# Output weights folded by channels, and feed-forward weights loaded in place, in a fused attention, gating and Fourier-mixing kernel

## The edit

The output weights' columns are reordered on the host; on the chip GpSimd forms sums and differences of column pairs, so that y comes out of the product already folded by channels. `cf` and its additions go, the two halves of the mixed spectrum are added without mirroring, the statistics are taken of each half, and `unfold` (VectorE) with `copy_u` (ScalarE) brings u back to plain channels, doubled, before the norm. The transform's tables are changed to match. W1 and W2 are loaded in groups of four chunks to where their low parts will stand; ScalarE makes the high parts and GpSimd the low parts. The first head's bits are written by engine copies instead of DMAs, and some loads and some products stand in another order.

```diff
@@ SyncE: heads 0 and 1, weights
-                if g % (2 * T) == 9 and 0 <= pair + 2 < NPAIR:
+                if g % (2 * T) == 9 and 0 < pair + 2 < NPAIR:
                     stack_bits(2 * (pair + 2))
-                if g % (2 * T) == 10 and 0 <= pair + 2 < NPAIR:
+                if g % (2 * T) == 10 and 0 < pair + 2 < NPAIR or g == FIRST + 4:
                     stack(2 * (pair + 2) + 1)
...
-            sp.wait_ge(g_hi_ready, 2 * CT * B)
-            sp.wait_ge(g_lo_ready, 2 * CT * B)
-            load_chunks(w_1, W1_N, stg_w, WCH, w1_loaded, w1_split)
-            sp.wait_ge(w1_split, W1_N)
-            load_chunks(w_2, W2_N, stg_w, WCH, w2_loaded, w2_split)
+            def load_group(src, dst, part, loaded, g):
+                at_ = (g * GROUP - part) * WCH
+                sp.dma_start(dst[:, at_:at_ + GROUP * WCH].rearrange("p (a x) -> p a x", a=GROUP),
+                             src[g * GROUP:(g + 1) * GROUP, :, :].rearrange("a p x -> p a x")).then_inc(loaded[g], 16)
+            sp.wait_ge(seq_done, len(SEQ))
+            for g in range(W1_FIRST // GROUP):
+                load_group(w_1, w1_raw, 0, w1_loaded, g)
+            sp.wait_ge(seq_done, len(SEQ) * B)
+            load_group(w_2, w2_raw[0], 0, w2_loaded, 0)
+            load_group(w_1, w1_raw, 0, w1_loaded, W1_FIRST // GROUP)
+            load_group(w_2, w2_raw[0], 0, w2_loaded, 1)
+            sp.wait_ge(ch_done, B * T)
+            load_group(w_2, w2_raw[1], PIECE, w2_loaded, 2)
+            load_group(w_2, w2_raw[1], PIECE, w2_loaded, 3)
@@ GpSimd: split_weights, order
-                copy(wa_hi[:, n * WA_CH:(n + 1) * WA_CH], raw).then_inc(wa_hi_done, 1)
-                pool.wait_ge(wa_hi_done, n + 1)
-                pool.tensor_tensor(wa_lo[...], raw, bits(wa_hi[...]), ALU.subtract).then_inc(wa_split, 1)
+                parts = [(raw, n * WA_CH)]
+                if n >= NH // 2:
+                    first, second = raw[:, 0:P], raw[:, P:2 * P]
+                    pool.tensor_tensor(wa_sum[:, :], first, second, ALU.add).then_inc(wa_folded, 1)
...
+                    pool.tensor_tensor(first, first, second, ALU.subtract).then_inc(wa_folded, 1)
...
+                    parts = [(first, at_), (wa_sum[:, :], at_ + CH)]
+                for src, at_ in parts:
+                    copy(wa_hi[:, at_:at_ + src.shape[1]], src).then_inc(wa_hi_done, 1)
...
-            for k in range(T):
-                lo_fold(0, k)
-            pool.wait_ge(val_done, 2 * CT * B)
-            lo_fold(1, 0)
-            lo_fold(1, 1)
-            split_w1((0, W1_EARLY // 4))
...
+            for b in range(B):
+                for k in range(T):
+                    lo_fold(b, k)
+            for chunk in range(W1_FIRST):
+                lo_w1(chunk)
+            lo_w2(0)
+            lo_w2(1)
+            for j in range(W2_N - 2):
+                if W1_FIRST + j < W1_N:
+                    lo_w1(W1_FIRST + j)
+                lo_w2(j + 2)
@@ ScalarE: first bits, weights
+                if pair == 0:
+                    act.activation(a2k[0][PEN:MX, :], hash_bits[D:D + 32, :], ACT.Copy, scale=BIG).then_inc(first_kbits, 1)
...
+            for chunk in range(3):
+                hi_w1(chunk)
+            hi_seq(1, 0)
+            hi_w1(3)
+            hi_seq(1, 1)
             deviations(0)
+            hi_zero(1)
+            hi_w1(4)
+            copy_u(0, 0)
+            hi_seq(1, 2)
...
@@ VectorE: first bits, folds, addition of the mixed spectrum, unfolding
+                if pair == 0:
+                    dve.wait_ge(bits_ready, 1)
+                    dve.tensor_copy(a2q[0][PEN:MX, :], hash_bits[0:32, :]).then_inc(first_qbits, 1)
...
-                dve.tensor_tensor(dst[:, 0:CH], up, down, ALU.add).then_inc(cf_ready, 1)
-                dve.tensor_tensor(dst[:, CH:C], up, down, ALU.subtract).then_inc(cf_ready, 1)
...
-                dve.tensor_tensor(u_lo, u_lo, cos[:, 0:C // 2 + 1], ALU.add).then_inc(u_step, 1)
-                dve.tensor_tensor(u_up, u_up, cos[:, C // 2 - 1:0:-1], ALU.add).then_inc(u_step, 1)
...
-                dve.tensor_tensor(u_sin, u_sin, sin[:, 0:C // 2], first).then_inc(u_step, 1)
-                dve.tensor_tensor(u_up, u_up, sin[:, C // 2 - 1:0:-1], second).then_inc(u_step, 1)
...
-                dve.bn_stats(stats[:, n, :], u_t).then_inc(stats_ready, 1)
+                dve.tensor_tensor(u_t[:, CH - 1:C], u_t[:, CH - 1:C], cos[:, 0:CH + 1], ALU.add).then_inc(u_step, 1)
+                dve.tensor_tensor(u_t[:, 0:CH - 1], u_t[:, 0:CH - 1], sin[:, 0:CH - 1], ALU.subtract if t < HT else ALU.add).then_inc(u_step, 1)
...
+                dve.bn_stats(stats[:, 0, n, :], u_t[:, CH:C]).then_inc(stats_ready, 1)
+                dve.bn_stats(stats[:, 1, n, :], u_t[:, 0:CH]).then_inc(stats_ready, 1)
...
+            def unfold(r, t):
...
+                dve.tensor_tensor(twice[:, 1:CH + 1], up(CH), down(CH), ALU.add).then_inc(unfold_step, 1)
+                dve.tensor_tensor(twice[:, C - 1:CH:-1], up(CH - 1), down(CH - 1), ALU.subtract).then_inc(unfold_step, 1)
+                dve.tensor_tensor(twice[:, 0:1], y[:, bass.ds(base + C - 1, 1)], y[:, bass.ds(base + CH - 1, 1)], ALU.subtract).then_inc(unfolded, 1)
@@ TensorE: order
-            along_channels(0, 0)
-            along_channels(0, 1)
             output(1, 2)
             output(1, 3)
-            along_channels(0, 2)
-            along_channels(0, 3)
+            along_channels(0, 0)
+            along_channels(0, 1)
             output(1, 4)
             output(1, 5)
-            along_channels(0, 4)
-            along_channels(0, 5)
+            for t in range(2, T):
+                along_channels(0, t)
             spectra(1)
```

More of the change, by code:

```diff
@@ L100 @@
 W1_N, W2_N = W1_COLS // WCH, W2_COLS // WCH
+GROUP = 4
+W1_FIRST = 12
 UN_J = 8
-W1_EARLY = 4
-W1_LATE = 2 * HT
 PIECE = W2_N // 2
@@ L115 @@
 FOLDS = (0, 3, 1, 4, 2, 5)
-NCF = 4
+NF = 4
 SEQ = ((0, 0), (1, 0), (0, 1), (1, 1))
@@ L340, in build @@
         y_ready = sem("y_ready")
-        w1_loaded = [sem(f"w1_loaded{i}") for i in range(2)]
-        w1_hi_done = sem("w1_hi_done")
-        w1_late_hi = sem("w1_late_hi")
+        w1_loaded = [sem(f"w1_loaded{i}") for i in range(W1_N // GROUP)]
+        w1_hi_ready = sem("w1_hi_ready")
         w1_split = sem("w1_split")
-        w2_loaded = [sem(f"w2_loaded{i}") for i in range(2)]
-        w2_hi_done = sem("w2_hi_done")
+        w2_loaded = [sem(f"w2_loaded{i}") for i in range(W2_N // GROUP)]
+        w2_hi_ready = sem("w2_hi_ready")
         w2_split = sem("w2_split")
@@ L368, in build @@
         rstd_step = sem("rstd_step")
+        unfold_step = sem("unfold_step")
+        unfolded = sem("unfolded")
+        u_ready = sem("u_ready")
         un_ready = sem("un_ready")
@@ L570, in split_weights @@
                 raw = stg_a[:, par * WA_CH:(par + 1) * WA_CH]
-                copy(wa_hi[:, n * WA_CH:(n + 1) * WA_CH], raw).then_inc(wa_hi_done, 1)
-                pool.wait_ge(wa_hi_done, n + 1)
-                pool.tensor_tensor(wa_lo[:, n * WA_CH:(n + 1) * WA_CH], raw, bits(wa_hi[:, n * WA_CH:(n + 1) * WA_CH]), ALU.subtract).then_inc(wa_split, 1)
+                parts = [(raw, n * WA_CH)]
+                if n >= NH // 2:
+                    pairs = n - NH // 2
+                    first, second = raw[:, 0:P], raw[:, P:2 * P]
+                    pool.tensor_tensor(wa_sum[:, :], first, second, ALU.add).then_inc(wa_folded, 1)
+                    pool.wait_ge(wa_folded, 2 * pairs + 1)
+                    pool.tensor_tensor(first, first, second, ALU.subtract).then_inc(wa_folded, 1)
+                    pool.wait_ge(wa_folded, 2 * pairs + 2)
+                    at_ = (n // 2) * C + n % 2 * P
+                    parts = [(first, at_), (wa_sum[:, :], at_ + CH)]
+                for src, at_ in parts:
+                    copy(wa_hi[:, at_:at_ + src.shape[1]], src).then_inc(wa_hi_done, 1)
+                pool.wait_ge(wa_hi_done, n + 1 + max(0, n - NH // 2 + 1))
+                for src, at_ in parts:
+                    lo = pool.tensor_tensor(wa_lo[:, at_:at_ + src.shape[1]], src, bits(wa_hi[:, at_:at_ + src.shape[1]]), ALU.subtract)
+                lo.then_inc(wa_split, 1)
             def lo_v(n):
@@ L618, in split_chunks @@
                         raw = stg[:, par * ch:(par + 1) * ch]
-                        at_ = bass.ds((2 * i + par - first) * ch, ch)
+                        at_ = bass.ds((2 * i + par) * ch, ch)
                         pool.wait_ge(loaded[par], 16 * (i + 1))
@@ L637, in _, with lo_w2 @@
+                pool.tensor_tensor(w1_lo[:, at_], w1_raw[:, at_], bits(w1_hi[:, at_]), ALU.subtract).then_inc(w1_split, 1)
+            def lo_w2(chunk):
+                piece, at_ = chunk // PIECE, slice(chunk % PIECE * WCH, (chunk % PIECE + 1) * WCH)
+                pool.wait_ge(w2_hi_ready, chunk + 1)
+                pool.tensor_tensor(w2_lo[piece][:, at_], w2_raw[piece][:, at_], bits(w2_hi[piece][:, at_]),
```

(140 more changed lines are left out.)

140 lines of the change are left out of this document (69 added, 71 removed).

## What the kernel has to compute

```python
# 1. attention within hash buckets (B=2, H=8, S=768, D=64)
q_bucket, k_bucket = bits of (q @ proj > 0), bits of (k @ proj > 0)    # 6 bits
scores = where(q_bucket == k_bucket, q @ k.T / sqrt(D), -1e9)
attn = exp(scores - max(scores)); attn /= attn.sum(-1) + 1e-9
x = (attn @ v) as (B, S, 512)
# 2. gated values
gate = sigmoid(causal_depthwise_conv(x, conv_w))                        # 5 taps
y = (gate * (x @ w_val)) @ w_out
# 3. Fourier mixing, norm, feed-forward
u  = y + real(fft(fft(y, axis=1), axis=2))                              # sequence, then channels
un = (u - mean(u)) / sqrt(var(u) + 1e-6)
out = u + relu(un @ w_ch1) @ w_ch2                                      # 512 -> 2048 -> 512
```

## The kernel as it stood

| | before |
|---|---|
| median of 3 runs | 719.19 us (718.88 to 719.68) |
| the profiled execution: its own time, its span | 720.74 us, 719.0 us |
| TensorE matmul busy | 675.1 us (94%) |
| VectorE, ScalarE, GpSimd busy | 400.7, 238.2, 193.1 us |
| chain that ended last | PE 85%, DVE 5%, DMA 3%, issue 2%, ACT 2%, POOL 2% |
| mean granted TensorE clock | 0.981 of full speed |
| staged weight loads (stg_w) | 32 of 256 KB, 2.6 us from issue to landing |

### Its profile

The page is one execution under the profiler, slowest core; times in us unless marked ns, Lnnn a source line. Parts: engine busy times, 40 slices in busy tenths (PEclk is TensorE's granted clock), DMA queues, the critical chain, the costliest instruction groups (busy, mean ns, idle before and its releaser), DMA issues.

```text
span 719.0 us, 9813 instructions
## 1 busy us (share of the span) xinstructions
PE 675.1 (94%) x3492; PEld 600.0 (83%) x3492; DVE 400.7 (56%) x647; ACT 238.2 (33%) x364; POOL 193.1 (27%) x189
## 2 busy tenths in 40 slices
PE   2699999999999999999969877999999999999998
PEld 2688888888888888898958767999999999999997
DVE  3566768797979788869967985212222122212112
ACT  2165555454545445644323232111111111211110
POOL 0011322222222243448713775781000000000000
PEclk9899999999999999999989996999999999999999
DMA  5854565555655432211100133330100010001001
GB/s 150 248 146 127 146 169 150 166 151 144 168 164 149 118 83 54 73 44 46 30 30 30 32 101 88 90 102 0 45 0 0 0 44 0 0 0 45 0 1 44
DMA packets 43845, 57.10 MB, mean 79 GB/s; under 512 B 21520, under 2 KB 25872, under 8 KB 43808
## 3 DMA queue, kind: packets, MB, share of 16 engines
q1 hardware_dynamic: 43808, 56.62, 28.2%
HBM read 31.29 MB, written 3.24 MB: 48 GB/s over the span
## 4 chain that ended last, share of the span: by engine, by line
PE 85%; DVE 5%; DMA 3%; issue 2%; ACT 2%; POOL 2%; SPq 1%; POOLq 0%; DVEq 0%
PE psum L1193 67%; PE psum L1278 5%; PE psum L1279 4%; DMA stg_w<-in_w 2%; DVE fold L1014 1%; PE psum L1285 1%; PE psum L1286 1%; DMA qk_raw<-in_qk 1%; PE psum L1287 1%; PE psum L1290 1%; PE psum L1291 1%; PE psum L1288 1%; PE psum L1260 1%; DVE cf L1022 1%; POOL w_lo L623 1%
## 5 line engine op out<-in xcount | busy, mean ns | idle before, releaser
L1164 DVE SCALAR_TENSOR_TENSOR h_lo<-psum,h_hi 128x384 fp32r<-128x384 f32 x64 | 35.7, 557 | 187.9 <-ACT h_hi L849 187.9
L888 DVE TENSOR_REDUCE max_col<-psum 128x1 f32<-128x768 f32 x96 | 91.3, 952 | 46.7 <-PE psum L1193 46.5
L849 ACT ACTIVATE h_hi<-psum 128x384 fp32r<-128x384 f32 x64 | 31.5, 492 | 214.6 <-PE psum L1193 214.6
L1193 PE MATMUL psum<-unt_hi,w_hi 128*128 (+1 forms) x256 | 88.2, 344 | 3.6 <-DVE y L1066 3.6
L704 ACT ACTIVATE probs<-psum 128x768 f32<-128x768 f32 x96 | 77.5, 809 | 39.9 <-PE psum L1193 39.9
L1193 PE MATMUL psum<-unt_lo,w_hi 128*128 (+1 forms) x256 | 87.3, 341 | 0.0
L1193 PE MATMUL psum<-unt_hi,w_lo 128*128 (+1 forms) x256 | 87.0, 340 | 0.0
L1193 PE MATMUL psum<-a1k,a1q 128*128 128x384 f32 x192 | 67.1, 350 | 10.5 <-DVE max_col L888 5.5
L1193 PE MATMUL psum<-a1q,a1k 128*128 128x384 f32 x192 | 76.0, 396 | 0.8 <-ACT a2q L692 0.8
L1193 PE MATMUL psum<-w_lo,h_hi 128*128 128x512 f32 x192 | 75.9, 395 | 0.0
L1193 PE MATMUL psum<-w_hi,h_lo 128*128 128x512 f32 x192 | 75.8, 395 | 0.0
(11 more groups left out here) (144 smaller groups left out, 1400.0 us busy)
## 6 DMA issues: line engine op xcount, KB each, us to landing
stg_w<-in_w SPq DMA_DIRECT2D x32, 256.0 KB, 2.6
qk_raw<-in_qk SPq DMA_DIRECT2D x16, 384.0 KB, 5.1
a1k<-qk_hi SPq DMA_DIRECT2D x32, 192.0 KB, 3.2
flag_b<-flag_dram SPq DMA_DIRECT2D x16, 384.0 KB, 4.3
a1q<-qk_hi SPq DMA_DIRECT2D x16, 192.0 KB, 2.8
a2q<-qk_hi SPq DMA_DIRECT2D x16, 192.0 KB, 3.5
a1q<-qk_lo SPq DMA_DIRECT2D x16, 192.0 KB, 3.6
a2k<-qk_lo SPq DMA_DIRECT2D x16, 192.0 KB, 3.8
```

The costliest lines, as they stand in the source:

```text
L849: act.activation(h_hi[:, (j % 2) * HALF:(j % 2 + 1) * HALF], psum[:, j % 2, 0:HALF], ACT.Relu).then_inc(h_hi_ready, 1)
L888: dve.tensor_reduce(max_col[:, i % T:i % T + 1], ring("s", i), AX.XY, ALU.max).then_inc(max_done, 1)
L1164: dve.scalar_tensor_tensor(h_lo[:, half], psum[:, j % 2, 0:HALF], 0.0, bits(h_hi[:, half]), ALU.max, ALU.subtract).then_inc(h_lo_ready, 1)
L1193: mm = pe.matmul(dst, lhs, rhs, start=first and n == 0, stop=last and n == len(pairs) - 1)
```

## A guess before measuring

The prediction took TensorE, busy for 94% of the span, to bound the kernel, so only its waits and clock could move. Its terms, 4 + 6 + 1 + 5 + 1 + 5 = 22 us off, gave 697 us, between 689 and 707.

## Measured

Faster: a run takes 2.4% less time than it did.

| | before | after |
|---|---|---|
| median, same chip | 719.04 us | 701.14 us (700.73 to 702.89, 4 runs) |
| ratio after / before | | 0.976, 95% interval 0.973 to 0.979 |
| the profiled execution: its own time, its span | 720.74 us, 719.0 us | 701.31 us, 699.5 us |
| TensorE matmul busy | 675.1 us | 671.5 us |
| VectorE, ScalarE, GpSimd busy | 400.7, 238.2, 193.1 us | 394.6, 258.8, 181.5 us |

The change takes 17.9 us off. On a second chip it took 17.2 us off. The number of matmuls is the same, 3492, and what moved are waits and clock: of the 19.5 us between the two spans, 15.9 are idle time of TensorE (43.9 us before, 28.0 after) and 3.6 are busy time, the same products at a higher clock. The profiled execution of before is a long one of its kind (its median is 719.19 us), so sums of trace rows come out some 1.5 us above the difference of the medians.

A forecast was written before the change was run, and what follows sets the result against it.

The forecast's parts named there:

- the shorter stalls: TensorE's shorter stalls, counted as 1 us beside the 5 us before the hidden layer.
- The start: First head's bits: engine copies replace DMA, heads 2 and 3 load earlier; 4 us of TensorE's 4.8 us wait.
- The turn to the spectra: TensorE's 7.2 us wait for g_lo: without cf additions VectorE ends some 8 us sooner, counted as 6 us.
- The cover for the spectrum's copies: Two outputs moved ahead of the channel transform cover 1 us of the 2.1 us wait for pq_t_lo.
- the unfolding is free because VectorE has room: Unfolding adds two half-width VectorE additions and a ScalarE copy per tile, where VectorE has room; no cost counted.
- Before the hidden layer: Waits for y (3.6 us) and unt_lo (2.5 us): in-place weights end the staging cycle, lighter addition helps; 5 us.
- The clock: Idle time lowers TensorE's clock: 3.6 and 3.4 us lost over 40 and 20 us; 5 us taken back.
- The way in which it could have become slower: ScalarE's queue stands on large W1 loads before the second spectrum's copies; 25 us late gives 722 us; slower: chance 0.05.

## Afterwards

### Why the prediction was right

The prediction was 697 us (689 to 707) and 22 us off; the change gave 701.1 us and 17.9 us off. The main cause is the one foreseen: with the same 3492 products TensorE waits 15.9 us less and is busy 3.6 us less, by a higher clock. Of single parts, the start alone took 4.3 us off; loading W1 and W2 in place took 7.1 us more off (and putting the staging back into the finished kernel cost 8.2 us); putting the old order of products back cost about 2.7 us. What is left, 3 to 4 us by subtraction, falls to the fold on chip. It was not run alone; two kernels that differ by little else stand 1.4 us (medians) or 3.3 us (ratios) apart.

That the number came out so near is in part luck, since the places where TensorE waits were off in both directions. In the two traces the waits at the start fell by 6.5 us (4 foreseen), at the turn to the spectra by 3.8 (6 foreseen), before the hidden layer and the second spectrum by 8.5 (6 foreseen with the shorter stalls), and those for the low parts of the spectrum rose by 3.5 (1 us less foreseen).

**The start: 4 us foreseen, 4.3 us measured, by a reason only half seen.** I argued with the 4.8 us wait for the first bits beside an earlier load. Only the load counts. SyncE waited 5.7 us for those bits with six issues and the load of heads 2 and 3 behind it. Replacing the DMA of the bits by two engine copies and moving the six issues ahead each gave the whole gain alone (4.2 and 5.1 us); in the second case TensorE's wait for the bits even grew from 4.8 to 6.1 us.

**The turn to the spectra: a step that failed.** I took 8 us off VectorE's series of gate products and folds by dropping the cf additions, and 6 us off TensorE's wait of 7.2 us. The wait fell by 3.8 us. The series' last low part of g came 11.0 us sooner, of which 6.7 us come with the start alone, so 4.3 in place of 8. The additions did cost 8 us (8.2 by their rows). I had counted only what VectorE no longer does, and not what it then meets. It ran into GpSimd, which splits the tables until 346.8 us and only then frees fold slots: 2.5 us of standing between gate products. Within the series it also stood 1.2 us for TensorE's value products, and for none before the change, and its low parts of g took 1.0 us more in all. VectorE's folds in that stretch after the change (start us, us, engine line op):

```profile
339.23 0.68 DVE L1092 TENSOR_TENSOR fold<-y 128x512 f32<-128x512 f32 x1
...
348.17 1.69 DVE L1092 TENSOR_TENSOR fold<-y 128x512 f32<-128x512 f32 x1 [2.55 <-POOL f_lo L649]
...
351.35 1.77 DVE L1092 TENSOR_TENSOR fold<-y 128x512 f32<-128x512 f32 x1
```

The same fold takes 0.68 us or 1.77 us. The long ones are no part of the shortfall, since the kernel before had three of them beside GpSimd's f_lo, and now there are two:

```profile
354.35 1.78 DVE L1014 TENSOR_TENSOR fold<-y 128x512 f32<-128x512 f32 x1
...
358.75 1.77 DVE L1014 TENSOR_TENSOR fold<-y 128x512 f32<-128x512 f32 x1
...
362.17 1.75 DVE L1014 TENSOR_TENSOR fold<-y 128x512 f32<-128x512 f32 x1
```

With six fold slots in place of four, the standing and 2.8 us of the g_lo wait went, and the time fell by 5.2 us; with the last two folds behind the gate products it fell by 5.6 us. The Trainium skill, page "SBUF — State Buffer", section "Who interferes with whom", says that a VectorE instruction with two SBUF inputs contends with a GpSimd instruction that reads SBUF, through a read interface that both use. The rows of the long folds agree: the folds have two SBUF inputs, and the long ones lie beside f_lo, which reads two. The short fold at 339.23 us also lay beside a GpSimd instruction with two SBUF inputs; there it was the GpSimd instruction that took longer (the high part of a table, 0.96 us; the same took 0.67 us at 345.35 us).

**The cover for the spectrum's copies: the term held, and another wait for the same tile came.** Two outputs ahead of the first channel transform were to cover 1 us of waiting for pq_t_lo. They did: the wait of 1.0 us there is gone, and with the old order of products it is back. But the sum of these waits rose from 2.1 to 5.6 us, in the second spectrum. **The step that failed is that the unfolding is free because VectorE has room.** I asked only how much work it is, not whose queue it stands in. Each unfolding on VectorE is followed by a ScalarE copy, and two of these copies stood ahead of the spectrum copies that TensorE waited for (3.3 and 2.3 us). Only moved behind them, with all of the work kept, they cost 6.1 us less. That is the largest piece of what the change left on the table.

**Before the hidden layer: 5 + 1 us foreseen, more measured.** The waits for unt_lo and y (2.5 and 3.6 us, and 1.1 us in two smaller ones for y), with one of 1.8 us for f_lo at the second sequence transform, are 0.5 us together after the change, 8.5 us less. With the start and the weights in place but folds and product order as before, waits of 1.5, 1.2 and 1.9 us for y, unt_lo and un stay, so something in the rest of the change takes part in it. That it is the lighter addition and the earlier norm fits, but is not shown.

**The clock: 5 us foreseen, 3.6 to 4.6 us measured.** TensorE's busy time fell by 3.6 us. By the mean granted clock it is 4.6 us: 0.981 over 719.0 us loses 13.7 us of full speed, 0.987 over 699.5 us loses 9.1 us. The forecast took back 5 of the 7.0 us that it saw lost (0.91 from 340 to 380 us and 0.83 from 420 to 440 us); a further 3.4 us stood behind them (0.83 from 440 to 460 us, now 1.00). And the new hole loses 5.2 us: 0.74 from 400 to 420 us, about half of that stretch at the lower of its two levels (1.2 and 2.4 GHz), after TensorE had waited 3.3 and 2.3 us. With the copies of u moved, that stretch has 1.00.

The way in which it could have become slower, ScalarE's queue standing on the large W1 loads, did not come. The 1,024 KB loads landed 7.7 us after their issue in the median, and ScalarE has no wait for them. But the same queue did stand still, on another engine's work in place of a DMA.

With the last two folds behind the gate products and the copies of u behind the spectrum copies together, the kernel takes 691.1 us, 11.2 us less than the changed one by the ratios (0.9609 for 0.9765), and 27.8 us less than before.

### What to carry to other kernels

When a change takes work off the engine that a wait names, walk that engine's instructions once more without it, and look for the next thing that it waits for; here it was a buffer slot that a slower engine frees. Work added off the critical engine can cost little by its length and much by its place (here 6.1 us for copies that were moved and not shortened): ask of every in-order queue what stands behind the new instruction, and whether what it waits for comes from a third engine. A DMA issue that waits holds all later issues of its queue, so it is the first thing to look at when loads start late.

### What the runs showed of the hardware that was not expected

- VectorE's additions with two SBUF inputs can lengthen beside GpSimd by up to about 1.1 us, and a small one by as much as a large one: a fold of 128x512 took 0.68 us, 1.02 and 1.11 us in two places, and 1.69 to 1.78 us beside f_lo; the unfolding's last element (128x1) took 0.14 us in most places and 1.24 us in one, beside GpSimd's f32 subtraction (w_lo, 1.47 us). A tiny instruction can thus cost as much as a large one's whole difference.
- Idle time of TensorE is paid twice. Without the 3.4 us wait for g_lo the time fell by 5.6 us, and TensorE's busy time for the same 3492 matmuls by 2.8 of them (671.6 to 668.8 us). Without 4.5 us of waits for pq_t_lo the busy time fell by 5.8 us (671.6 to 665.8 us); the time itself fell by only 6.1 us, since other waits were longer in that execution: unt_lo and y by 1.2 us, max_col at the start by 2.6 us. The granted clock rose from 0.94 and 0.97 to 1.00 in the first case and from 0.74 to 1.00 in the second, each over 20 us windows.
